# Linear attention and two expert stages on one core: the attention's output made channel-major in column tiles, its turn left out

## The chip, the cores and the metric

The kernel runs on 1 core of one Trainium2 chip. The metric is the device time of one execution in microseconds. An execution of the program before the change took 971.42 us (median of 3 runs, 969.88 to 972.33). The engines are PE (TensorE, the matrix array, with its weight loads shown as PEld), DVE (VectorE), ACT (ScalarE), POOL (GpSimd) and SP (which issues transfers).

## The reference, cut to what matters

Three stages follow each other: a linear attention with complex decays, a gated product of two matrix products, and a layer of eight experts. The change lies in the first.

```python
def _attn_ref(q, k, v, a_re, a_im):          # B, H, S, D = 4, 8, 768, 48
    mag = np.sqrt(a_re * a_re + a_im * a_im)
    scale = np.minimum(mag, 0.999) / (mag + 1e-06)
    a_re_n, a_im_n = (a_re * scale, a_im * scale)
...
    for t in range(S):
        ar, ai = (a_re_n[:, :, t, :, None], a_im_n[:, :, t, :, None])
        new_re = ar * S_re - ai * S_im
        new_im = ar * S_im + ai * S_re
        kv = np.einsum('bhd,bhe->bhde', k[:, :, t], v[:, :, t])
        S_re, S_im = (new_re + kv, new_im)
        y[:, :, t] = np.einsum('bhd,bhde->bhe', q[:, :, t], S_re)

def _moe_ref(x, w_a, w_b, w_out):            # x: 3072 rows of 384 channels, y of all heads
    return (x @ w_a) * (x @ w_b) @ w_out
```

The recurrence is computed in chunks: inside a chunk of 128 positions as masked scores times values, and from chunk to chunk through a state of 48 x 48 numbers per head, complex.

## The kernel before, in words

The sequence of each of the 4 batches is cut in two halves, which makes 8 units, u = 0 to 7. A unit has 3 chunks (j = 0 to 2) of 128 positions. The 8 heads stand in 4 pairs. In the tiles of q and k, the channels of a pair's two heads lie on partitions 0 to 47 and 64 to 111 (`HOFF` is 64, `LANES` 112). For u = 0 and 1, and for the last units, the code is written out; the units between run in a loop over batches. In the slot of unit u, PE does two things in an order written out by hand: the attention of unit u, and the gated products of unit u - 1 and then u.

For each chunk the attention issues on PE:
- `scores(j)`, 16 matmuls, line 390: a head's keys against its queries, 48 rows each, into PSUM banks 5 and 6 (`SC`). It waits for `x_split` of the chunk before, since the chunk's output also lies in bank 5.
- `turn_keys(j, c)`, two times 4 transposes, line 404, which ACT copies to `ktn` (line 663).
- `adds(j)`, 8 matmuls, line 415: the key-value sums. Both heads of a pair are one matmul of 112 x 96, of which only the two diagonal blocks are used. DVE adds them to the state (lines 1118 and 1120), multiplies by the decay and writes `zst` (line 1140).
- `values(j)`: 8 matmuls, line 423, masked scores (`att`, which DVE makes at line 1099) against values, with positions on the output's partitions; and, where a state is carried in (20 of the 24 chunks, all but the first of each batch), 8 more, line 430, the queries against `zst`, added into the same place.
- `turn_values(j)`, line 440: ACT has copied the result to `ysb` (line 669), and three 128 x 128 transposes bring the channels to the partitions.

ACT then makes the high part of x (line 673, `xh`) and DVE the low part (line 1106, `xl`, which sets `x_split`). `up(n, x)`, line 343, multiplies both with the weights, 9 matmuls of 384 columns; ACT copies the results (line 639), POOL multiplies them, and `down(n)`, line 359, makes 3 matmuls of 393 columns.

In the same slot DVE and ACT prepare the decays of unit u + 1 and begin u + 2 (lines 582 to 618 on ACT, 847 to 994 on DVE). All engines run their lists in order. In the slot of unit 0, which has no earlier unit's products to fill in, `warm(n)` issues n matmuls of no use.

Of the kernel before, what the change touches and what calls it, by code (L numbers as in the profile page):

```python
# [14 lines left out]
P = 128  # L15
# [85 lines left out]
def gated_attention(nc, s, con, lg, shared, slots, q_t, k_t, are_t, aim_t, v_t, w_a, w_b, w_out, w9, w1, w2, consts, token_ids, out):  # L101
# [5 lines left out]
    with ExitStack() as ctx:  # L107
# [20 lines left out]
        ysb = sb("ysb", [P, DM])  # L128
# [6 lines left out]
        stages = [t.rearrange("p (k f) -> p k f", k=KC) for t in (x1[:].rearrange("p c e -> p (c e)"), vt[:, 1].rearrange("p c e -> p (c e)"),  # L135
                                                                  qk2[:, 1, 0, 0:KC * F1 // 4], qk2[:, 1, 1, 0:KC * F1 // 4])]
        wt = [asb[:, 0], asb[:, 1], bsb[:, 0], bsb[:, 1], ysb[:], att[:, 0].rearrange("p a t -> p (a t)")[:, 0:DM]]
# [13 lines left out]
        Y, XT = SC, SC  # L151
# [38 lines left out]
        def _(sp):  # L190
# [128 lines left out]
        def _(pe):  # L319
            def slot(b, par):  # L320
# [55 lines left out]
                def scores(j):  # L376

                    if j == 0:
                        pe.wait_ge(s["ld_v"][par], 16 * (b + 1))
# [29 lines left out]
                def adds(j):  # L409

                    pe.wait_ge(s["kt_copied"], 6 * u + 2 * j + 2)
                    pe.wait_ge(s["a_masked"], 6 * u + 2 * j + 2)
                    for c in range(2):
                        for pr in range(PAIRS):
                            mm = pe.matmul(ps[:LANES, UB + c, pr * 2 * D:(pr + 1) * 2 * D], ktn[:, c, pr],
                                           vt[:, par, j, pr * 2 * D:(pr + 1) * 2 * D], start=True, stop=True)
                    mm.then_inc(s["u_ready"], 1)

                def values(j):

# [12 lines left out]
                    mm.then_inc(s["y_ready"], 1)  # L433
                    warm(4)

# [1247 lines left out]
```

## Time and profile before

| | |
|---|---|
| median of 3 runs | 971.42 us (969.88 to 972.33) |
| profiled execution | 975.43 us, of which the span 973.6 us |
| PE busy | 906.8 us, 93% of the span |
| DVE busy | 677.3 us, 70% |
| ACT busy | 377.9 us, 39% |
| POOL busy | 144.9 us, 15% |
| mean granted clock of PE | 0.981 |

The span reaches from the first to the last instruction of the profiled execution; what lies around it is 1.8 us. Units 0 to 7 take the stretch from about 70 to 780 us, some 89 us each; before it weights are prepared, and behind it the experts run. A matmul of f32 appears as two passes in the trace. Matmuls are pipelined, so a single one's duration is longer than the distance from one to the next; the distances are what add up. The idle time that a row shows in brackets is that of its engine just before it, with what ended it.

### The profile page before, as it was taken

What the parts mean: (1) busy time and instruction counts of PE and PEld (TensorE: products, weight loads), DVE (VectorE), ACT (ScalarE), POOL (GpSimd) and SP (SyncE); (2) the same over time, 40 slices, a digit from 0 to 9 for tenths busy, and PEclk for the clock granted to TensorE, in tenths of its full rate; (3) what the DMA queues carried; (4) which work ended last, traced back from release to release, by engine and by line L of the source; (5) the groups of instructions that cost most, each with busy time, mean ns of one, the idle gap of its engine ahead of it and who ended that gap; (6) DMA issues with size and microseconds to landing.
All of it is one profiled execution on the core that took longest, in us unless ns stands there. A gap on an engine that the chain in (4) does not pass through costs nothing. (4 is left out here: it accounts for less than half of the span.)

```text
span 973.6 us, 15991 instructions
## 1 busy us (share of the span) xinstructions
PE 906.8 (93%) x5758; PEld 792.7 (81%) x5758; DVE 677.3 (70%) x1421; ACT 377.9 (39%) x841; POOL 144.9 (15%) x142
## 2 busy tenths in 40 slices
PE   1899899999999999999999999999999993999997
PEld 0598878887887888878878878887888873999997
DVE  5978797788679877967887787879322104875771
ACT  5663145226413532442254144324222223554550
POOL 1000011012101200210111021012101462001001
PEclk9999899999999999999999999999999995999999
DMA  9826522072034205210620352011125414666540
GB/s 239 212 70 191 115 57 51 17 171 66 24 74 116 66 18 134 82 49 18 171 60 24 73 132 58 17 49 50 41 81 185 172 65 151 222 225 226 182 156 26
DMA packets 58901, 100.60 MB, mean 103 GB/s; under 512 B 8934, under 2 KB 50552, under 8 KB 58816
## 3 DMA queue, kind: packets, MB, share of 16 engines
q1 hardware_dynamic: 42576, 76.29, 28.5%
q10 hardware_dynamic: 13680, 18.68, 6.6%
q0 software_dynamic: 2560, 4.51, 1.2%
q8 instruction: 50, 0.82, 0.4%
q14 instruction: 35, 0.29, 0.1%
HBM read 82.32 MB, written 15.77 MB: 101 GB/s over the span
## 5 line engine op out<-in xcount | busy, mean ns | idle before, releaser
L359 PE MATMUL ps<-s_wo,s_gsb 128*128 128x393 f32 x576 | 205.0, 494 | 0.0
L1221 POOL TENSOR_TENSOR s_gsb<-s_asb,s_bsb 128x384 f32<-128x384 f32 x96 | 102.7, 1070 | 675.8 <-ACT s_bsb L639 675.8
L359 PEld LDWEIGHTS ps<-s_wo,s_gsb 128*128 128x128 f32 x576 | 106.5, 190 | 56.0 <-POOL s_gsb L1221 0.3
L343 PE MATMUL ps<-s_xh,s_wah 128*128 128x384 f32 x288 | 85.2, 404 | 1.4 <-ACT s_asb L639 0.9
L639 ACT COPY s_asb<-ps 128x384 f32<-128x384 f32 x96 | 45.7, 476 | 96.1 <-PE ps L343 94.8
L343 PE MATMUL ps<-s_xh,s_wbh 128*128 128x384 f32 x288 | 69.9, 351 | 6.0 <-ACT s_bsb L639 5.7
L1099 DVE TENSOR_TENSOR s_att<-ps,con 128x512 f32<-128x512 f32 x48 | 30.9, 687 | 59.7 <-PE ps L390 59.7
L639 ACT COPY s_bsb<-ps 128x384 f32<-128x384 f32 x96 | 45.5, 474 | 57.4 <-PE ps L343 57.4
L343 PE MATMUL ps<-s_xh,s_wbl 128*128 128x384 f32 x288 | 66.3, 339 | 0.0
L343 PE MATMUL ps<-s_xl,s_wbh 128*128 128x384 f32 x288 | 66.2, 338 | 0.0
L343 PEld LDWEIGHTS ps<-s_xh,s_wah 128*128 128x128 f32 x288 | 50.4, 189 | 19.0 <-ACT s_asb L639 2.9
L343 PE MATMUL ps<-s_xl,s_wah 128*128 128x384 f32 x288 | 65.8, 337 | 0.0
L343 PE MATMUL ps<-s_xh,s_wal 128*128 128x384 f32 x288 | 65.7, 337 | 0.0
L663 ACT COPY s_ktn<-ps 128x448 f32<-128x448 f32 x48 | 25.5, 531 | 82.5 <-PE ps L404 82.5
L343 PEld LDWEIGHTS ps<-s_xh,s_wbh 128*128 128x128 f32 x288 | 49.2, 190 | 10.1 <-ACT s_bsb L639 10.1
L669 ACT COPY s_ysb<-ps 128x384 f32<-128x384 f32 x24 | 11.5, 481 | 113.4 <-PE ps L430 104.7
L343 PEld LDWEIGHTS ps<-s_xl,s_wbh 128*128 128x128 f32 x288 | 51.9, 189 | 0.0
L343 PEld LDWEIGHTS ps<-s_xh,s_wbl 128*128 128x128 f32 x288 | 51.8, 189 | 0.0
L343 PEld LDWEIGHTS ps<-s_xl,s_wah 128*128 128x128 f32 x288 | 51.5, 188 | 0.0
L343 PEld LDWEIGHTS ps<-s_xh,s_wal 128*128 128x128 f32 x288 | 51.4, 188 | 0.0
L390 PE MATMUL ps<-s_qk 48*128 48x128 f32 x384 | 41.3, 292 | 8.8 <-DVE s_xl L1106 8.6
L423 PE MATMUL ps<-s_vt,s_att 128*128 128x48 f32 x384 | 45.8, 272 | 0.0
(241 smaller groups left out, 1951.0 us busy)
## 6 DMA issues: line engine op xcount, KB each, us to landing
s_wo<-in_w_out ACTq DMA_DIRECT2D x95, 192.0 KB, 2.4
s_tp<-in_w SPq DMA_DIRECT2D x8, 1536.0 KB, 6.3
s_gim<-in_w SPq DMA_DIRECT2D x8, 1536.0 KB, 7.3
s_vt<-in_v_t SPq DMA_DIRECT2D x8, 576.0 KB, 6.4
out_rows<-s_x SPq DMA_DIRECT2D x21, 192.0 KB, 3.8
s_gim<-in_aim_t SPq DMA_DIRECT2D x16, 216.0 KB, 3.3
s_gre<-in_are_t SPq DMA_DIRECT2D x16, 216.0 KB, 4.4
s_qk<-in_k_t SPq DMA_DIRECT2D x16, 216.0 KB, 4.0
```

Source lines behind the costliest of these rows:

```text
L343: mm = pe.matmul(ps[:, bank, 0:TG], w_[:, c, f * P:(f + 1) * P], x_[:, of, c], start=(i == 0), stop=(i == len(products) - 1))
L359: mm = pe.matmul(ps[:, DOWN + t, 0:ROW_OUT], gsb[:, n % 2, t * P:(t + 1) * P], wo[:, f % WO_BUFS], start=(f == 0), stop=(f == NF1 - 1))
L390: mm = pe.matmul(ps[:, SC + v, pr * CH:(pr + 1) * CH], lanes(kf, pr, j, v), lanes(qf, pr, j, v), start=(c == 0), stop=(c == 1))
L423: mm = pe.matmul(ps[:, Y, h * D:(h + 1) * D], att[:, h % 2, h // 2], vt[:, par, j, h * D:(h + 1) * D], start=(h == 0), stop=(not carried a ...
L639: act.copy((asb, bsb)[x][:, n % 2], ps[:, (UP_A, UP_B)[x], 0:TG]).then_inc(s["ab_copied"], 1)
L663: act.copy(ktn[:, c].rearrange("p a l -> p (a l)"), ps[:, KT, 0:PAIRS * LANES])\
L669: act.copy(ysb[:], ps[:, Y, 0:DM]).then_inc(s["y_copied"], 1)
L1099: dve.tensor_tensor(att[:, v], ps[:, SC + v].rearrange("p (a t) -> p a t", a=PAIRS), mask, ALU.mult).then_inc(s["a_masked"], 1)
L1221: pool.tensor_tensor(gsb[:, x % 2], asb[:, x % 2], bsb[:, x % 2], ALU.mult).then_inc(s["g_ready"], 1)
```

## The change

The output of a chunk is made with channels on the partitions at once, in 12 blocks of 32 channels. Block n goes to the 32 partitions of quarter n % 4 and to columns n // 4 * 128. Each block is a matmul with 32 weight columns, taken from the values or from `zst`, and 128 moving columns, taken from `att` or the queries. Every third block has channels of two heads; for the values it takes two matmuls, with 16 zero columns in each. The tile of values therefore grows from 96 to 112 columns a pair, the 16 between the heads being set to zero once by POOL, and v is loaded in two transfers. `ORDER` gives the order of the blocks: four at a time, one in each quarter. The carried blocks run in three rounds: single heads (48 rows), mixed (112 rows), single heads again; between the first and the second PE waits for its own matmuls (`y_half`). The key-value sums become one matmul of 48 x 48 per head, on columns 0 to 47 or 64 to 111 of the array. They wait for `z_ready`, which the carried terms did before. The turn, the tile `ysb`, ACT's copies to it, and 8 of the warming matmuls behind each turn are gone.

```diff
-                sp.dma_start(vt[:, par].rearrange("p c e -> p (c e)"), pick(v_t, u)).then_inc(s["ld_v"][par], 16)
+                src = pick(v_t, u).rearrange("p (n v e) -> p n v e", v=2, e=D)
+                for v in range(2):
+                    dst = vt[:, par].rearrange("p c (a l) -> p (c a) l", l=LANES)[:, :, HOFF * v:HOFF * v + D]
+                    sp.dma_start(dst, src[:, :, v]).then_inc(s["ld_v"][par], 16)
...
+        ORDER = ((0, 4, 8), (5, 1, 9), (2, 10, 6), (3, 7, 11))
...
+                    if par == 1 or j > 0:
+                        pe.wait_ge(s["z_ready"], 2 * (2 * CU - 1) * b + 2 * (CU * par + j))
                     for c in range(2):
                         for pr in range(PAIRS):
-                            mm = pe.matmul(ps[:LANES, UB + c, pr * 2 * D:(pr + 1) * 2 * D], ktn[:, c, pr],
-                                           vt[:, par, j, pr * 2 * D:(pr + 1) * 2 * D], start=True, stop=True)
+                            heads = vt[:, par, j, pr * LANES:(pr + 1) * LANES]
+                            for v in range(2):
+                                own = slice(HOFF * v, HOFF * v + D)
+                                mm = pe.matmul(ps[own, UB + c, (2 * pr + v) * D:(2 * pr + v + 1) * D], ktn[:, c, pr, own], heads[:, own],
+                                               start=True, stop=True, tile_position=(0, HOFF * v))
...
-                    for h in range(H):
-                        mm = pe.matmul(ps[:, Y, h * D:(h + 1) * D], att[:, h % 2, h // 2],
-                                       vt[:, par, j, h * D:(h + 1) * D], start=(h == 0),
-                                       stop=(not carried and h == H - 1), skip_group_check=True)
+                    for x in range(3):
+                        for quad in range(4):
+                            n = ORDER[quad][x]
+                            heads = vt[:, par, j, n // 3 * LANES:(n // 3 + 1) * LANES]
+                            for v in ((0, 1) if mixed(n) else (n % 3 // 2,)):
+                                first = QUAD + D // 3 * v if mixed(n) else (HOFF + D // 3) * v
+                                mm = pe.matmul(block(n), heads[:, first:first + QUAD], att[:, v, n // 3], start=(x == 0),
+                                               stop=(not carried and x == 2), skip_group_check=True, tile_position=(0, n % 4 * QUAD))
                     if carried:
-                        pe.wait_ge(s["z_ready"], 2 * (2 * CU - 1) * b + 2 * (CU * par + j))
-                        for c, t in enumerate((q, qi)):
-                            for pr in range(PAIRS):
-                                mm = pe.matmul(ps[:, Y, pr * 2 * D:(pr + 1) * 2 * D], lanes(t, pr, j),
-                                               zst[:LANES, c, pr], start=False,
-                                               stop=(c == 1 and pr == PAIRS - 1), skip_group_check=True)
+                        for x in range(3):
+                            if x == 1:
+                                mm.then_inc(s["y_half"], 1)
+                                pe.wait_ge(s["y_half"], (2 * CU - 1) * b + CU * par + j)
+                            for c, t in enumerate((q, qi)):
+                                for quad in range(4):
+                                    n = ORDER[quad][x]
+                                    pr, v = n // 3, None if mixed(n) else n % 3 // 2
+                                    rows = slice(0, LANES) if v is None else slice(HOFF * v, HOFF * v + D)
+                                    mm = pe.matmul(block(n), zst[rows, c, pr, n % 3 * QUAD:(n % 3 + 1) * QUAD], lanes(t, pr, j, v), start=False,
+                                                   stop=(c == 1 and x == 2), skip_group_check=True,
+                                                   tile_position=(rows.start, n % 4 * QUAD))
...
-                    at_least("xt_ready", CU * u + j)
-                    act.copy(ysb[:], ps[:, Y, 0:DM]).then_inc(s["y_copied"], 1)
-
-                def high_part(j):
-                    act.wait_ge(s["xt_ready"], CU * u + j + 1)
```

How the order of PE's instructions changes is seen in chunk 1 of unit 1. Before, from the values to the products behind the turn, with the semaphores that an instruction waits for:

```order
L415 MATMUL ps<-s_vt,s_ktn 112x96 [waits a_masked,kt_copied]
L415 MATMUL ps<-s_vt,s_ktn 112x96 x7
L423 MATMUL ps<-s_vt,s_att 128x48 x8
L430 MATMUL ps<-s_zst,s_qk 128x96 [waits z_ready]
L430 MATMUL ps<-s_zst,s_qk 128x96 x3
L430 MATMUL ps<-s_zst,s_gim 128x96 x4
L343 MATMUL ps<-s_xh,s_wah 128x384 [waits ab_copied]
L343 MATMUL ps<-s_xh,s_wah 128x384 x2
L343 MATMUL ps<-s_xl,s_wah 128x384 x3
L343 MATMUL ps<-s_xh,s_wal 128x384 x3
L440 MATMUL ps<-con,s_ysb 128x128 [waits y_copied]
L440 MATMUL ps<-con,s_ysb 128x128 x2
```

After, at the same place, lines counted in the changed kernel (448 the values, 460 the carried blocks, 347 the products):

```order
L426 MATMUL ps<-s_vt,s_ktn 48x48 [waits z_ready,a_masked,kt_copied]
L426 MATMUL ps<-s_vt,s_ktn 48x48 x15
L448 MATMUL ps<-s_att,s_vt 32x128 x16
L460 MATMUL ps<-s_qk,s_zst 32x128 x4
L460 MATMUL ps<-s_gim,s_zst 32x128 x4
L460 MATMUL ps<-s_qk,s_zst 32x128 [waits y_half]
L460 MATMUL ps<-s_qk,s_zst 32x128 x3
L460 MATMUL ps<-s_gim,s_zst 32x128 x4
L460 MATMUL ps<-s_qk,s_zst 32x128 x4
L460 MATMUL ps<-s_gim,s_zst 32x128 x4
L347 MATMUL ps<-s_xh,s_wah 128x384 [waits ab_copied]
L347 MATMUL ps<-s_xh,s_wah 128x384 x2
```

The turn between the products has gone, and the products now follow on the carried blocks without a wait for ACT. The values are twice as many matmuls, the carried terms three times as many, with one wait among them.

On ACT, in chunk 0 of unit 1, the copy to `ysb` stood ahead of the high part of x:

```order
L603 ACTIVATE s_gim<-s_gim 128x384 [waits av]
L669 COPY s_ysb<-ps 128x384 [waits xt_ready,y_ready]
L673 CAST s_xh<-ps 128x3x128 [waits xt_ready]
L601 ACTIVATE s_gim<-s_tp,con 128x384 [waits mag]
L603 ACTIVATE s_gim<-s_gim 128x384 [waits av]
L639 COPY s_asb<-ps 128x384 [waits up_a,g_ready]
L663 COPY s_ktn<-ps 128x448 [waits u_ready,kt_ready]
L639 COPY s_bsb<-ps 128x384 [waits up_b]
```

After (684 is the high part, 679 the copy of the keys, 655 that of the products, 617 and 619 the decays' inverse):

```order
L619 ACTIVATE s_gim<-s_gim 128x384 [waits av]
L684 CAST s_xh<-ps 128x3x128 [waits y_ready]
L617 ACTIVATE s_gim<-s_tp,con 128x384 [waits mag]
L619 ACTIVATE s_gim<-s_gim 128x384 [waits av]
L655 COPY s_asb<-ps 128x384 [waits up_a,g_ready]
L679 COPY s_ktn<-ps 128x448 [waits u_ready,kt_ready]
L655 COPY s_bsb<-ps 128x384 [waits up_b]
```

The high part now waits for PE's matmuls themselves (`y_ready`), and one copy and one turn fewer lie before it.

## Rows read from the trace of the kernel before

**Rows 1.** The page, part 1: busy us, share of the span, instructions.
```profile
PE 906.8 (93%) x5758; PEld 792.7 (81%) x5758; DVE 677.3 (70%) x1421; ACT 377.9 (39%) x841; POOL 144.9 (15%) x142
```

**Rows 2.** Stretches: us, busy of PE, PEld, DVE, ACT, POOL, clock, DMA share, GB/s.
```profile
...
425.50:514.50 89.00, 85.92 (x546) 73.18 (x545) 72.91 (x154) 34.62 (x88) 12.74 (x12) 1.00 0.30 74
...
692.00:780.00 88.00, 88.00 (x572) 76.79 (x572) 20.80 (x57) 20.10 (x55) 19.05 (x19) 1.00 0.36 124
```

**Rows 3.** PE in order of time, unit 4: start, us, instruction, passes, idle before.
```profile
...
436.23 2.21 PE L359 MATMUL ps<-s_wo,s_gsb 128*128 128x393 f32 x6
...
438.28 0.49 PE L440 MATMUL ps<-con,s_ysb 128*128 128x128 f32 x3
...
438.52 0.77 PE L343 MATMUL ps<-s_xh,s_wah 128*128 128x384 f32 x3
...
440.28 0.49 PE L390 MATMUL ps<-s_qk 48*128 48x128 f32 x4
...
440.61 0.39 PE L390 MATMUL ps<-s_gim 48*128 48x128 f32 x4
...
440.83 0.39 PE L390 MATMUL ps<-s_qk 48*128 48x128 f32 x4
...
446.67 1.72 PE L415 MATMUL ps<-s_vt,s_ktn 128*112 128x96 f32 x16
...
448.23 1.91 PE L423 MATMUL ps<-s_vt,s_att 128*128 128x48 f32 x16
...
449.98 1.10 PE L430 MATMUL ps<-s_zst,s_qk 112*128 112x96 f32 x8
...
451.75 0.77 PE L343 MATMUL ps<-s_xh,s_wah 128*128 128x384 f32 x3
...
456.51 0.49 PE L390 MATMUL ps<-s_qk 48*128 48x128 f32 x4 [1.05 <-DVE s_xl L1106]
...
```

**Rows 4.** DVE in order of time, the same unit.
```profile
...
439.39 0.56 DVE L1106 TENSOR_TENSOR s_xl<-ps,s_xh 128x384 fp32r<-128x384 f32 x1 [0.84 <-ACT s_xh L673]
...
452.07 1.14 DVE L1140 TENSOR_TENSOR s_zst<-s_tp 48x384 f32<-48x384 f32 x2 [0.89 <-PE ps L430]
...
455.82 0.56 DVE L1106 TENSOR_TENSOR s_xl<-ps,s_xh 128x384 fp32r<-128x384 f32 x1
...
464.67 1.14 DVE L1120 TENSOR_TENSOR s_wst<-ps,s_zst 48x384 f32<-48x384 f32 x2 [2.06 <-PE ps L415]
...
470.90 0.56 DVE L1106 TENSOR_TENSOR s_xl<-ps,s_xh 128x384 fp32r<-128x384 f32 x1 [0.44 <-ACT s_xh L673]
...
```

**Rows 5.** DVE in order of time, chunk 0 of unit 5.
```profile
...
526.49 1.14 DVE L1140 TENSOR_TENSOR s_zst<-s_tp 48x384 f32<-48x384 f32 x2 [1.12 <-PE ps L430]
...
529.34 0.56 DVE L1106 TENSOR_TENSOR s_xl<-ps,s_xh 128x384 fp32r<-128x384 f32 x1 [1.71 <-ACT s_xh L673]
...
```

**Rows 6.** PE in order of time, later in unit 4.
```profile
...
494.13 0.79 PE L343 MATMUL ps<-s_xh,s_wah 128*128 128x384 f32 x3 [0.43 <-ACT s_asb L639]
...
```

**Rows 7.** PE in order of time, unit 0; then stretches as in rows 2.
```profile
...
100.18 0.67 PE L390 MATMUL ps<-s_qk 48*128 48x128 f32 x4 [2.24 <-DVE s_xl L1106]
...
100.63 0.65 PE L390 MATMUL ps<-s_gim 48*128 48x128 f32 x4
...
101.06 0.65 PE L390 MATMUL ps<-s_qk 48*128 48x128 f32 x4
...
97.00:101.00 4.00, 1.76 (x14) 1.44 (x14) 2.98 (x8) 0.06 (x1) 0.00 (x0) 0.92 0.00 0
...
455.00:458.00 3.00, 1.95 (x29) 1.64 (x29) 1.35 (x3) 0.58 (x2) 1.00 (x1) 1.00 0.21 66
...
```

**Rows 8.** DMA issues (KB, us to landing); SP and DVE in order of time.
```profile
...
s_vt<-in_v_t SPq DMA_DIRECT2D x8, 576.0 KB, 6.4
...
479.96 1.89 SPq L228 DMA_DIRECT2D s_gg<-s_gg  x2
...
488.76 0.36 DVE L1135 TENSOR_TENSOR s_tp<-s_wst,s_gg 112x192 f32<-112x192 f32 x1 [0.33 <-DVE s_tp L940]
...
```

More of the change, by code:

```diff
@@ L134, in gated_attention @@
         empty = gsb[:].rearrange("p n t -> p (n t)")[:, 0:ROW]
-        stages = [t.rearrange("p (k f) -> p k f", k=KC) for t in (x1[:].rearrange("p c e -> p (c e)"), vt[:, 1].rearrange("p c e -> p (c e)"),
+        stages = [t.rearrange("p (k f) -> p k f", k=KC) for t in (x1[:].rearrange("p c e -> p (c e)"), vt[:, 1].rearrange("p c e -> p (c e)")[:, 0:KC * F1 // 4],
                                                                   qk2[:, 1, 0, 0:KC * F1 // 4], qk2[:, 1, 1, 0:KC * F1 // 4])]
-        wt = [asb[:, 0], asb[:, 1], bsb[:, 0], bsb[:, 1], ysb[:], att[:, 0].rearrange("p a t -> p (a t)")[:, 0:DM]]
+        wt = [asb[:, 0], asb[:, 1], bsb[:, 0], bsb[:, 1]] + [att[:, x].rearrange("p a t -> p (a t)")[:, 0:DM] for x in range(2)]
         minus = sb("minus", [P, P], F32R)
@@ L378, in scores @@
                     if j == 0:
-                        pe.wait_ge(s["ld_v"][par], 16 * (b + 1))
+                        pe.wait_ge(s["ld_v"][par], 32 * (b + 1))
+                        if static and u < 2:
+                            pe.wait_ge(s["v_pads"], u + 1)
                     at_least("x_split", CU * u + j)
@@ new lines, in mixed @@
+                    def mixed(n):
+                        return n % 3 == 1
+                    for x in range(3):
[6 more added lines that the diff above has]
+                                               stop=(not carried and x == 2), skip_group_check=True, tile_position=(0, n % 4 * QUAD))
@@ L433, in values @@
                     mm.then_inc(s["y_ready"], 1)
                     warm(4)
-                def turn_values(j):
-                    pe.wait_ge(s["y_copied"], CU * u + j + 1)
-                    for c in range(KC):
-                        mm = pe.transpose(ps[:, XT, c * P:(c + 1) * P], ysb[:, c * P:(c + 1) * P], ident)
-                    mm.then_inc(s["xt_ready"], 1)
-                    warm(8)
                 def ranks(batch):
@@ L495, in slot @@
                 up(3, 1)
-                if has_att:
-                    turn_values(2)
                 down(2)
@@ L664, in keys, with high_part @@
                        .then_inc(s["kt_copied"], 1)
[L666 removed]
+                def high_part(j):
                     act.wait_ge(s["y_ready"], CU * u + j + 1)
[L668 to L672 removed]
                     act.copy(xh[:, par, :, j * CH:(j + 1) * CH],
@@ L698, in slot @@
                 if has_att:
-                    values(0)
                     high_part(0)
@@ L708, in slot @@
                     keys(1, 1)
-                    values(1)
                 gate(2, 0)
@@ L718, in slot @@
                 gate(3, 0)
-                if has_att:
-                    values(2)
                 gate(3, 1)
@@ L1248, in _ @@
             pool.memset(gim[:, :, :, PAIR3], 0.0).then_inc(s["pads_ready"], 1)
+            for par in range(2):
+                if par == 1:
+                    pool.wait_ge(s["wt_turned"], NF1)
+                pool.memset(vt[:, par].rearrange("p c (a l) -> p (c a) l", l=LANES)[:, :, D:HOFF], 0.0).then_inc(s["v_pads"], 1)
             pool.wait_ge(s["st_init"], 16 * (TILE // P))
@@ L1620, in build @@
             sq1 mag2 y0 mag r0 prodd sq2 norm2 nr0 q_made k_made dv av
-            a_ready a_masked kt_ready kt_copied u_ready u_added z_ready y_ready y_copied xt_ready xt_copied
+            a_ready a_masked kt_ready kt_copied u_ready u_added z_ready y_half y_ready v_pads xt_copied
             up_a up_b ab_copied g_ready down_done o_copied lg_copied
```

13 lines of the change are left out of this document (5 added, 8 removed).

## The prediction

> **What bounds the kernel now.** I read the page's busy times first. TensorE (PE) works 906.8 us of a 973.6 us span, 93% [rows 1]: most of what the others do is hidden behind it. A view cut by units shows where it is not: a middle unit keeps PE busy 85.92 of 89.00 us and VectorE (DVE) 72.91, while unit 7, which prepares no later unit, keeps PE busy 88.00 of 88.00 and DVE only 20.80 [rows 2]. So the last unit is pure PE, and in units 1 to 6 DVE is a close second. The order in time of one even unit shows how they interlock [rows 3, 4]. PE waits 1.05 us at the scores of chunk 2 for DVE's low part of x, line 1106 [rows 3], and DVE in turn has waited 0.89 us at line 1140 for PE's carried terms [rows 4]. What the change saves on PE therefore counts only as far as DVE can follow.
>
> **What one pass costs.** Every f32 matmul shows as two passes (16 for the 8 of line 415). Sixteen passes of line 423, 128 weight columns and 48 moving ones, take 449.98 - 448.23 = 1.75 us, 0.109 each. The 16 of line 430 also have 128 weight columns but 96 moving ones and take 451.75 - 449.98 = 1.77, 0.111 each. Line 415, 112 weight columns, takes 448.23 - 446.67 = 1.56, 0.0975 each [rows 3]. Twice the moving columns cost almost nothing and fewer weight columns cost less, so these stages are bound by the weight load, about 0.86 ns a column, with the stream hidden under it. A stream alone is seen in line 359: 6 passes of 393 columns in 2.05 us, 0.34 each, 0.87 ns a column [rows 3]. So a pass costs the longer of the two: 128 moving columns 0.11 us, 48 columns 0.042, 32 weight columns (0.028) hidden.
>
> The scores show what disjoint parts of the array do: two heads on rows 0 to 47 and 64 to 111, 128 columns each, take 0.22 us for 4 passes (440.61 to 440.83), 0.055 on average [rows 3]. That is two tiles at a time, by rows. No row shows tiles by columns; this is the unknown of the change.
>
> The Trainium skill, "TensorE: Matmul & The Clock Gate" (Part 3, The mechanism), says that a weight load overlaps running matmuls only where their row groups differ, and the column tiles of a 128-row matmul share theirs. By that rule the passes would come one after the other, as in rival 2. The trace disagrees for the full array: line 430 hides 48 more moving columns than line 423 under loads on the same rows, at 0.002 us a pass.
>
> **The change on PE, per chunk.**
> Now, carried: sums 1.56, values 1.75, carried terms 1.77, turn 438.52 - 438.28 = 0.24; together 5.32 us [rows 3]. Not carried (4 of the 24 chunks): 1.56 + 1.75 + 0.24 = 3.55.
> After, with tiles side by side:
> - Sums: 16 matmuls, 32 passes of 48 by 48 on two tiles: 16 x 0.042 = 0.67.
> - Values: 16 matmuls, since the 4 mixed blocks take two; 8 passes on each of four tiles: 8 x 0.109 = 0.87.
> - Carried: 24 matmuls in three rounds, 12 passes on each tile: 12 x 0.109 = 1.31.
> - Changes of tile shape. The first four passes of the scores take 440.61 - 440.28 = 0.33 us where the next take 0.22 [rows 3]; the 0.11 is the least that a change costs, and with as much again behind the last passes it is 0.22. I take 0.15 each, nearer to the row. There are six in a carried chunk, three otherwise: 0.90 and 0.45. The wait for y_half, PE on its own matmuls, adds the rest of a pass's latency, for which no row stands alone: at least nothing, at most the 0.22 once more; I take 0.2.
> Sum: 0.67 + 0.87 + 1.31 + 1.10 = 3.95 carried, a saving of 1.37; not carried 0.67 + 0.87 + 0.45 = 1.99, a saving of 1.56. Over 20 and 4 chunks PE would be relieved of 34 us.
>
> **How much of that counts.**
> - Even units (2, 4, 6), chunk 0: the low part waits 0.84 us for the high part [rows 4]. The turn and the copy to ysb leave that chain, so x_split comes 0.84 earlier. Where the scores are held by x_split they start 456.51 - 455.82 = 0.69 us after the low part does; here they start 440.28 - 439.39 = 0.89 after it [rows 3, 4], so PE is late by 0.20 now. It would be ready 1.56 earlier, but is held to 0.84 + 0.20 = 1.04. ACT's 24 copies cost nothing otherwise: ACT has room.
> - Odd units (1, 3, 5), chunk 0: DVE waited 1.12 and 1.71 us here [rows 5], more than 1.37, so PE's saving counts whole.
> - Chunk 1: DVE waited 0.89 for the carried terms and then runs to the low part without another wait [rows 4]; only 0.89 of the saving counts. PE's wait of 1.05 grows by 1.37 - 0.89 to about 1.5.
> - Chunk 2: DVE's sum waits 2.06 for line 415, which comes 1.56 - 0.67 - 0.15 = 0.74 sooner, and the low part's 0.44 also goes [rows 4]: DVE gains 1.18. Later in the unit PE waits 0.43 for ACT [rows 6], whose list holds there the squares and inverses of DVE's decays, so PE's 1.37 is held to about 1.1.
> Even units 1.04 + 0.89 + 1.1 = 3.0, odd ones 1.37 + 0.89 + 1.1 = 3.4, three of each: 19.2. Unit 7 is all PE: 3 x 1.37 = 4.1. Unit 0 counts zero: with no products to do, PE waits there for DVE already (2.24 us) [rows 7]. Together 23.3 us.
>
> **What should cost nothing.** v arrives as two transfers of 128 x 12 pieces of 192 bytes instead of one. It lands now in 6.4 us [rows 8] and is issued at the end of unit u's values for unit u + 2, so more than a unit of 89 us ahead; ten times as slow would still be hidden. Behind it on SP stand the stores and line 228's totals, issued at 479.96 and read by DVE at 488.76 [rows 8]: SP may lose some 5 us before anyone waits; beyond that each microsecond would be lost in each unit. The sums now wait for z_ready before they start, but the state they wait for is written in the chunk before (at 452.07 for chunk 2, whose scores start at 456.51 [rows 3, 4]). POOL's two memsets lie ahead of unit 0.
>
> **The forecast.** The profiled execution took 975.4 us, its span 973.6; less 23.3 that is 952.1. It is 4.0 us longer than the median of the runs, 971.4, and the same saving from that gives **948 us**.
>
> **Rivals.**
> 1. *Tiles overlap in part.* If passes come every 0.0377 us on average, 112 x 0.0377 + 1.10 = 5.32, the whole gain is gone; the forecast rests on (0.67 + 0.87 + 1.31)/112 = 0.0254. Halfway, 0.031, a carried chunk saves 0.7 and a unit about 2: 16 us less, **956**. For it: no row has four tiles. The Trainium skill, "TensorE: Matmul & The Clock Gate" (Measured speedup vs the span model), gives 2.38 times for three column tiles; an estimate from that page, 0.79 of the full rate, would put the passes at 0.032 and the time beside this rival. No run here shows it yet.
> 2. *Column tiles do not overlap (slower).* Then a carried chunk takes 32 x 0.042 + 80 x 0.109 + 1.10 = 11.2 us, 5.8 more than now, and the others 1.7 more: 20 x 5.8 + 4 x 1.7 = 123, **1094**. Nothing hides it, PE being the bound. Against it: the scores' tiles do overlap.
> 3. *Passes come no closer than the scores' 0.055 us (slower).* 112 x 0.055 + 1.10 = 7.26, 1.94 more than now, and 64 x 0.055 + 0.45 = 3.97 in the others, 0.42 more; DVE's chain is pushed by as much: 20 x 1.94 + 4 x 0.42 = 40.5, **1012**. This is the closest spacing that any row shows, and it decides from 0.0377 on. Against it: 0.055 is two tiles of 0.11, each bound by its own load or stream, not by the issue of instructions.
> 4. *The clock falls in the grown waits.* Around the wait of 2.24 us in unit 0 the mean granted clock is 0.92 of 2.4 GHz, so the lower level, 1.2 GHz, was in force for a part; around the wait of 1.05 us it stays 1.00 [rows 7]. The new waits of about 1.0 and 1.5 us lie between. If it falls once in every second unit, its scores take 8 x (0.43 - 0.22) = 1.7 us longer (four passes there take 101.06 - 100.63 = 0.43 [rows 7]): with the turns behind them perhaps 2.5 us in four units, 10 of the 23.3, **958**. In unit 0 three times eight warming matmuls go too, and its waits grow to 3 us and more; DVE sets the pace there, so I count nothing, with up to 3 us of loss.
>
> **Chances.** Forecast 0.62 (its own range 940 to 957), rival 1 0.12, rival 2 0.05, rival 3 0.12, rival 4 0.09. The lower end is PE's whole relief, if DVE held nothing of it back: 971.4 - 34 = 937; I take 938. Upward the range reaches over rivals 1 and 4 to no change at all, 976; the slower cases and the outermost of the others, about 2 in 10, stay outside. A measurement of this kernel can tell about 0.3% from no change, 2.9 us. Faster: 0.62 and most of rivals 1 and 4, 0.79; same 0.04; slower 0.17.
>
> **What the next profile would show.** Right, if the lines of values and carried terms take about 0.9 and 1.3 us plus gaps, four matmuls starting together; if line 1106's waits for ACT vanish, and PE's waits before the scores of chunks 1 and 2 of even units grow to about 1 and 1.5 us; and if unit 7 is shorter by 4 us. Wrong, if the values take over 1.8 us a chunk (rivals 2, 3), if the granted clock leaves 1.00 in units 1 to 6 (4), or if DVE waits for the totals behind the transfers of v. The sum would be off by its gaps if a change of shape costs much more than 0.15 us: at 0.38 nothing is left.

## The result and the profile after

The changed kernel takes 957.70 us (median of 4 runs, 952.77 to 959.21) against 970.83 (median of 4) for the kernel before: 0.9855 of its time, 95% interval 0.9815 to 0.9894. The sign and the range of the prediction held, but 13.1 us were gained where the sum had 23.3, and the time lies just outside the 940 to 957 of the forecast itself. The profiled execution took 952.77 us, its span 950.9. All medians here are of fast executions: one alone was slow, at 960.09 us in the run with POOL's product shortened, and that run's median is of the other five.

The page of the changed kernel, its span and busy times, and the transfers of v; they answer to [rows 1, 8].

```profile
span 950.9 us, 18594 instructions
PE 865.6 (91%) x7070; PEld 728.7 (77%) x7070; DVE 681.6 (72%) x1421; ACT 366.0 (38%) x817; POOL 147.8 (16%) x144
...
s_vt<-in_v_t SPq DMA_DIRECT2D x16, 288.0 KB, 7.0
```

PE has 906.8 - 865.6 = 41.2 us less to do (forecast 34, without the 24 warming matmuls of unit 0 that went too), with more and smaller passes. The transfers of v land in 7.0 us each, not far from the 6.4 of the one before.

Two stretches of the changed kernel, units 4 and 7, with the columns of [rows 2]:

```profile
417.50:503.50 86.00, 80.95 (x696) 65.60 (x696) 73.86 (x154) 33.28 (x85) 13.24 (x12) 1.00 0.36 77
677.00:762.00 85.00, 84.63 (x762) 69.88 (x762) 20.68 (x57) 19.01 (x53) 20.01 (x20) 1.00 0.38 130
```

Unit 4 takes 86.0 us in place of 89.0. The 3.0 us are what the forecast had for an even unit, but by another sum: PE's work in it fell by 85.92 - 80.95 = 5.0 us (forecast 3 x 1.37 = 4.1), and 2.0 of it (forecast 1.1) turned into waiting. Unit 7 is still all PE.

PE in order of time, chunk 1 of unit 4, to be held against [rows 3]: the change's own instructions, then the next scores.

```profile
436.79 0.93 PE L426 MATMUL ps<-s_vt,s_ktn 128*48 128x48 f32 x32
437.65 1.12 PE L448 MATMUL ps<-s_att,s_vt 128*32 128x128 f32 x32
438.69 0.42 PE L460 MATMUL ps<-s_qk,s_zst 48*32 48x128 f32 x8
438.94 0.40 PE L460 MATMUL ps<-s_gim,s_zst 48*32 48x128 f32 x8
439.42 0.42 PE L460 MATMUL ps<-s_qk,s_zst 112*32 112x128 f32 x8
439.67 0.40 PE L460 MATMUL ps<-s_gim,s_zst 112*32 112x128 f32 x8
440.00 0.42 PE L460 MATMUL ps<-s_qk,s_zst 48*32 48x128 f32 x8
440.24 0.40 PE L460 MATMUL ps<-s_gim,s_zst 48*32 48x128 f32 x8
440.57 0.79 PE L347 MATMUL ps<-s_xh,s_wah 128*128 128x384 f32 x3
...
445.67 0.49 PE L396 MATMUL ps<-s_qk 48*128 48x128 f32 x4 [1.70 <-DVE s_xl L1113]
```

The start of one line to that of the next is its price: sums 0.86, values 1.04, carried terms 1.88, together 3.78 us (forecast 3.95, before 5.32). The column tiles do run side by side. The last row is PE's wait before the third scores, 1.70 us where it was 1.05 (forecast about 1.5).

DVE and ACT in the same unit, where [rows 4, 6] were read; the last row is PE's. Behind them stand the rows of ACT's and PE's waits there in the kernel before:

```profile
441.23 1.14 DVE L1147 TENSOR_TENSOR s_zst<-s_tp 48x384 f32<-48x384 f32 x2
...
453.14 1.14 DVE L1127 TENSOR_TENSOR s_wst<-ps,s_zst 48x384 f32<-48x384 f32 x2 [1.35 <-PE ps L426]
...
458.49 1.25 DVE L914 TENSOR_TENSOR s_tp<-s_gim 128x288 f32<-128x288 f32 x1
459.78 0.56 DVE L1113 TENSOR_TENSOR s_xl<-ps,s_xh 128x384 fp32r<-128x384 f32 x1
...
471.43 0.52 ACT L625 ACTIVATE s_gre<-s_tp 128x384 f32<-128x384 f32 x1 [4.48 <-DVEq L948]
...
472.78 0.79 PE L347 MATMUL ps<-s_xh,s_wbh 128*128 128x384 f32 x3 [1.25 <-ACT s_bsb L655]
```

```profile
482.58 0.52 ACT L609 ACTIVATE s_gre<-s_tp 128x384 f32<-128x384 f32 x1 [3.27 <-DVEq L941]
...
489.88 0.79 PE L343 MATMUL ps<-s_xh,s_wbh 128*128 128x384 f32 x3 [0.56 <-ACT s_bsb L639]
```

DVE's waits for the carried terms (0.89) and for the high part (0.44) are gone, as forecast. But others grew: ACT's squares wait 4.48 us for DVE (3.27 before), ACT's copies stand behind the squares, and PE waits 1.25 us for a copy (0.56 before). Over the whole execution (the view of PE's waits: total, count, longest), after and then before:

```profile
PE ps L396 <- DVE s_xl L1113: 19.5, 11, 4.2
...
PE ps L347 <- ACT s_bsb L655: 12.3, 14, 1.3
```

```profile
PE ps L390 <- DVE s_xl L1106: 8.6, 8, 2.2
PE ps L343 <- ACT s_bsb L639: 5.7, 7, 2.4
```

So 17.5 us of PE's relief went into these two, where the sum held back 34 - 23.3 = 10.7. Of the growth of 10.9 us in the first, 5.3 stand in unit 0 (3.38 and 4.17 us for 2.24), for which nothing was counted. Two candidates for the missing gain stood in this profile: DVE's row L914, 1.25 us long in front of the third low part (**theory 1**: DVE gives the tail of a unit back), and the clock (**theory 2**: rival 4). Stretches with their clock, as above, of unit 0 [rows 7] and around two of the longer waits:

```profile
96.80:107.00 10.20, 8.21 (x66) 7.41 (x68) 5.82 (x11) 1.06 (x2) 0.00 (x0) 0.50 0.07 17
...
355.00:359.60 4.60, 2.92 (x29) 2.60 (x29) 3.22 (x9) 1.44 (x4) 1.22 (x1) 1.00 0.14 43
359.60:363.00 3.40, 3.40 (x24) 2.85 (x23) 1.59 (x3) 0.53 (x1) 0.00 (x0) 0.50 0.02 5
530.00:533.70 3.70, 2.01 (x23) 1.70 (x23) 2.60 (x4) 0.99 (x4) 1.22 (x1) 1.00 0.17 53
533.70:537.10 3.40, 3.40 (x26) 2.93 (x24) 1.33 (x3) 0.37 (x1) 0.00 (x0) 0.50 0.02 5
```

In units 3 and 5 the granted clock leaves 2.4 GHz for 1.2 (0.50) right behind the wait of 1.7 us ahead of the third scores. The profiled execution of before shows no such row in units 1 to 6.

### The profile page after: what moved, and what is told of

Its sections match the earlier page's. It is cut to its first block and busy times, and to the rows that moved or that the text cites. A ratio compares the mean times of both kernels' runs of the same rounds, so it can differ in the third digit from the quotient of the medians.

```text
span 950.9 us, 18594 instructions
## 1 busy us (share of the span) xinstructions
PE 865.6 (91%) x7070; PEld 728.7 (77%) x7070; DVE 681.6 (72%) x1421; ACT 366.0 (38%) x817; POOL 147.8 (16%) x144
## 5 line engine op out<-in xcount | busy, mean ns | idle before, releaser
L1228 POOL TENSOR_TENSOR s_gsb<-s_asb,s_bsb 128x384 f32<-128x384 f32 x96 | 105.1, 1095 | 600.1 <-ACT s_bsb L655 600.1
L347 PE MATMUL ps<-s_xh,s_wah 128*128 128x384 f32 x288 | 87.2, 411 | 3.8 <-DVE s_xl L1113 2.7
L347 PE MATMUL ps<-s_xh,s_wbh 128*128 128x384 f32 x288 | 69.2, 349 | 12.3 <-ACT s_bsb L655 12.3
L396 PE MATMUL ps<-s_qk 48*128 48x128 f32 x384 | 43.2, 303 | 19.8 <-DVE s_xl L1113 19.5
L396 PEld LDWEIGHTS ps<-s_qk 48*128 48x128 f32 x384 | 32.0, 202 | 29.5 <-issue 16.3
L1409 PE MATMUL eps<-e_w2h,e_hh 128*128 128x384 f32 x128 | 43.4, 339 | 0.0
```

Of the source, the lines that this page charges most:

```text
L347: mm = pe.matmul(ps[:, bank, 0:TG], w_[:, c, f * P:(f + 1) * P], x_[:, of, c], start=(i == 0), stop=(i == len(products) - 1))
L396: mm = pe.matmul(ps[:, SC + v, pr * CH:(pr + 1) * CH], lanes(kf, pr, j, v), lanes(qf, pr, j, v), start=(c == 0), stop=(c == 1))
L1228: pool.tensor_tensor(gsb[:, x % 2], asb[:, x % 2], bsb[:, x % 2], ALU.mult).then_inc(s["g_ready"], 1)
L1409: mm = pe.matmul(ps[:, Y2 + t, 0:DM], h_[:, f, t * P:(t + 1) * P], w_[:, par, f], start=(f == 0 and i == 0), stop=(f == NF2 - 1 and i == 2))
```

## The experiments

**The changed kernel again.**

> The changed kernel itself once more, as the control of the three beside it: 953 to 959 us, 0.982 to 0.989 of the kernel before. If the profiled execution's start (the first scores 2.8 us earlier than in the kernel before) belongs to the change, it is there again; if it was chance, the first scores stand elsewhere.

957.27 us, 0.9859 of before (0.9839 to 0.9880); the profiled execution took 951.35. Its first scores stand at 67.44 us; before had them at 66.50 and the first profile of the changed kernel at 63.67. The 2.8 us at the start were not the change's. This execution kept the full clock in units 1 to 6, so its rows can be set beside those of before (PE in order of time, starts of the scores and of the experts' first matmul):

| us | unit 1 | unit 4 | its chunk 1 | chunk 2 | unit 5 | unit 7 | experts |
|---|---|---|---|---|---|---|---|
| before | 158.67 | 425.87 | 440.28 | 456.51 | 514.76 | 691.83 | 818.97 |
| changed | 159.08 | 417.90 | 430.59 | 445.95 | 503.89 | 675.77 | 798.50 |

Chunk 0 of unit 4 gained 1.72 us, chunk 1 0.87, the third chunk with the rest of the unit 0.31. Unit 4 is not typical in chunk 0: PE of the kernel before idled 0.62 us there (at 428.55, for nothing that the profile shows), in this unit alone; chunk 0 of units 2 and 6 gained 0.95 and 1.26, of the odd units 1.62, 1.62 and 1.99 (unit 1, where PE of the kernel before idled 0.42 us for ACT). Added up over units 1 to 6, chunk 0 gave 9.2 us (forecast 7.2), chunk 1 5.3 (5.3), the third chunk with the rest 2.0 (6.6). Units 1 to 6 together gained 533.16 - 516.69 = 16.5, unit 7 4.4: 20.9 us.

What a fall costs is read from the two executions of the changed kernel, PE in order of time: the third scores of unit 3 and the first of unit 4, in the first profile:

```profile
358.53 0.49 PE L396 MATMUL ps<-s_qk 48*128 48x128 f32 x4 [1.68 <-DVE s_xl L1113]
...
417.61 0.49 PE L396 MATMUL ps<-s_qk 48*128 48x128 f32 x4
```

and in this one:

```profile
360.59 0.48 PE L396 MATMUL ps<-s_qk 48*128 48x128 f32 x3 [1.68 <-DVE s_xl L1113]
...
417.90 0.49 PE L396 MATMUL ps<-s_qk 48*128 48x128 f32 x4
```

59.08 us with the fall, 57.31 without: 1.8 us. The same wait of 1.68 us stands ahead of both, so it makes a fall possible and not certain.

**Fillers in the waits.** Ahead of the second and third scores:

```diff
-                    at_least("x_split", CU * u + j)
                     at_least("u_added", 2 * (CU * u + j))
+                    for i in range((0, 4, 8)[j]):
+                        pe.matmul(ps[:, KT, 0:TG], wah[:, i % KC, 0:P], wah[:, i % KC, 0:TG], start=True, stop=True)
+                    at_least("x_split", CU * u + j)
...
                     mm.then_inc(s["y_ready"], 1)
-                    warm(4)
+                    warm(12)
```

> The changed kernel with matmuls that nobody reads (0.17 us each) put where TensorE waits for s_xl: four ahead of a unit's second scores, eight ahead of its third, and eight more behind each values stage of unit 0. Clock theory: the waits that grew there (0.75 and 1.7 us) bring the granted clock down; without the falls in units 3 and 5 (1.2 and 1.4 us) and with unit 0's shortened (1.4 us) the time comes to 952 to 955 us against some 957.5 for the changed kernel. Rival: the falls come whether the waits are filled or not, and the time stays within 1 us, or rises by what the fillers run past the wait.

954.86 us, ratio 0.9834 (0.9807 to 0.9860), not to be told from the control's. The fillers ran past the wait in odd units. So the second try has none in the second chunk of odd units and none in unit 7:

```diff
-                    for i in range((0, 4, 8)[j]):
+                    for i in range(0 if static and u == NU - 1 else (0, 4 * (1 - par), 8)[j]):
```

> As the run with fillers, but only where the trace of that run shows a wait long enough for them: four ahead of the second scores in even units alone, eight ahead of the third, none in unit 7, and unit 0 as there. There the fillers ran 0.7 us past the wait in each odd unit and in unit 7 (4 us in all). Clock theory: with the mean clock at 0.982 to 0.986 and nothing run past, 949 to 952 us against 957.3 of the changed kernel. Rival, that the clock costs next to nothing in the timed executions: 955 us or more.

952.73 us, ratio 0.9814 (0.9789 to 0.9839): 4.5 us less than the control (the intervals touch), just above the 949 to 952 that theory 2 named. The mean granted clock of the timed executions (medians) is 0.974 for the changed kernel, 0.981 here and 0.987 for the kernel before. In the profile, unit 0 takes 2.8 us less than the control's, and units 1 to 7 go in step with it, units 1 to 6 at full clock in both. So theory 2 holds for a part, but the 4.5 us are not split between unit 0 and the falls behind it.

**POOL's product cut short.**

```diff
-                pool.tensor_tensor(gsb[:, x % 2], asb[:, x % 2], bsb[:, x % 2], ALU.mult).then_inc(s["g_ready"], 1)
+                part = slice(0, 32 if x == 3 else TG)
+                pool.tensor_tensor(gsb[:, x % 2, part], asb[:, x % 2, part], bsb[:, x % 2, part], ALU.mult).then_inc(s["g_ready"], 1)
```

> The changed kernel with POOL's product of a unit's last column block (the one that starts beside DVE's s_tp L914) cut to 32 of 384 columns; the other 352 columns are left out, so that unit's last down products use old numbers. Theory that DVE's row stands still while POOL's product runs: L914's long row (1.25 us) goes back to 0.46, the rows behind it start 0.8 us earlier in units 1 to 6, and the time falls by some 3 to 5 us to 952 to 955 us. Rival, that the length of that row has another source (an instruction's place in the program, a load): it stays 1.25 us and the time stays at 957 us.

952.66 us, ratio 0.9802 (0.9766 to 0.9838), 4.6 us below the control, with a clock of 0.973, which is the control's. In the changed kernel the product of unit 4 stands so in POOL's order of time:

```profile
458.38 1.05 POOL L1228 TENSOR_TENSOR s_gsb<-s_asb,s_bsb 128x384 f32<-128x384 f32 x1 [12.59 <-ACT s_bsb L655]
```

and all DVE rows of line 914 in it (shortest, median and longest in ns), behind those of the same line in the kernel before, are

```profile
L907 DVE TENSOR_TENSOR s_tp<-s_gim x24: 452/452/459, 33.5 to 650.6; 128x288 f32<-128x288 f32 x24
...
L914 DVE TENSOR_TENSOR s_tp<-s_gim x24: 447/459/1256, 33.4 to 635.9; 128x288 f32<-128x288 f32 x24
```

With the product cut short they are

```profile
L914 DVE TENSOR_TENSOR s_tp<-s_gim x24: 449/452/508, 33.7 to 629.1; 128x288 f32<-128x288 f32 x24
```

The long rows (one in each of units 1 to 6) are gone, and each of these units is 0.5 to 0.9 us shorter than the control's, 4.8 us in all. In the changed kernel L914 starts at 458.49, 0.11 us behind the product, and ends at 459.74, 0.31 behind its end. In the kernel before, the product ran from 470.40 to 471.40, beside DVE's wait of 0.44 us and the low part at 470.90 [rows 4], which reads PSUM and keeps its 0.56 us. The Trainium skill, "SBUF — State Buffer" (SBUF: two separate sides), says that a DVE operation with two SBUF inputs and a GpSimd operation that reads SBUF lock each other out for a whole instruction; the trace agrees, at 0.8 us an encounter. Theory 1 is shown for these 4.8 us.

**DVE and ACT in another order.** Nothing added or left out:

```diff
                 added(0)
-                state(0)
                 low_part(0)
+                state(0)
...
                 state(1)
+                low_part(1)
                 prep("first_gates")
                 prep("pair_products")
-                low_part(1)
                 masked(2)
                 prep("pair_sums")
-                added(2)
                 prep("next_pairs", 1)
                 prep("next_pairs", 2)
-                low_part(2)
                 prep("next_pairs", 3)
+                added(2)
+                low_part(2)
...
-                gate(2, 0)
                 if has_att:
                     high_part(1)
+                gate(2, 0)
```

> The changed kernel with the work of DVE and ACT put in another order, nothing added or left out: low_part(0) ahead of state(0), low_part(1) right behind state(1), added(2) and low_part(2) behind the third next_pairs, and ACT's high_part(1) ahead of gate(2, 0). Theory that the missing gain stands in waits for DVE: TensorE's waits on s_xl (19.5 us) and on s_bsb (12.3 us) mostly vanish, the time falls to 930 to 942 us. Rival, that TensorE's own work or the clock took it: the waits move elsewhere or the rows get longer, and the time stays above 950 us.

927.65 us, 0.9552 of before (0.9531 to 0.9573), below the 930 to 942 that were named, with a clock of 0.983. PE's waits, as above:

```profile
PE ps L396 <- DVE s_xl L1113: 4.7, 2, 3.7
PE ps L347 <- ACT s_bsb L655: 3.3, 6, 0.6
```

The scores' waits on s_xl fell from 19.5 to 4.7 us (the two left are in unit 0) and those on s_bsb from 12.3 to 3.3. The same order in the kernel before:

> The kernel before (values not channel-major) with the same new order of DVE's and ACT's work as the run that came to 927.7 us. Theory that waits for DVE hid the change's worth: the kernel before has less to gain from the order (its TensorE waited 8.6 us on s_xl and 6.6 us on s_asb and s_bsb), it comes to 953 to 962 us, and the change is then worth 25 to 34 us in this order in place of 13.5. Rival, that the order helps both alike by 43 us and the change is worth 13 us in either: 938 to 943 us.

952.82 us, ratio 0.9818 (0.9793 to 0.9843), at the edge of the 953 to 962 of the theory. The change is worth 952.82 - 927.65 = 25.2 us in this order and 13.5 in the old one. Waits for DVE and ACT hid a part of the rest; the table behind the next runs shows how much.

**Which part gives what.** The sums alone, in the kernel before; then the values alone, in the changed kernel:

```diff
-                            mm = pe.matmul(ps[:LANES, UB + c, pr * 2 * D:(pr + 1) * 2 * D], ktn[:, c, pr],
-                                           vt[:, par, j, pr * 2 * D:(pr + 1) * 2 * D], start=True, stop=True)
+                            for v in range(2):
+                                own = slice(HOFF * v, HOFF * v + D)
+                                head = slice((2 * pr + v) * D, (2 * pr + v + 1) * D)
+                                mm = pe.matmul(ps[own, UB + c, head], ktn[:, c, pr, own], vt[:, par, j, head],
+                                               start=True, stop=True, tile_position=(0, HOFF * v))
```

```diff
-                            for v in range(2):
-                                own = slice(HOFF * v, HOFF * v + D)
-                                mm = pe.matmul(ps[own, UB + c, (2 * pr + v) * D:(2 * pr + v + 1) * D], ktn[:, c, pr, own], heads[:, own],
-                                               start=True, stop=True, tile_position=(0, HOFF * v))
+                            mm = pe.matmul(ps[:LANES, UB + c, pr * LANES:(pr + 1) * LANES], ktn[:, c, pr], heads, start=True, stop=True)
...
-                        more = ps[p, UB:UB + 2, 0:DM].rearrange("p c (a e) -> p c a e", a=PAIRS)[:, :, :, v * D:(v + 1) * D]
+                        more = ps[p, UB:UB + 2, 0:PAIRS * LANES].rearrange("p c (a e) -> p c a e", a=PAIRS)[:, :, :, p]
```

> The kernel before with one part of the change alone: the key-value sums per head in column tiles of 64; values, carried terms and their turn as before. The rows give 1.56 us for the sums before and 0.86 us after: 0.7 us a chunk. If TensorE is what counts in the first two chunks and DVE's start in the third, 0.7 us in each of 20 chunks less what POOL's product takes back in the third: 958 to 963 us. Rival, that the gain of the whole change is that of the sums and the channel-major values give nothing: 956 to 958 us; the other rival, that it is all of the values: 968 us or more.

957.32 us, ratio 0.9859 (0.9832 to 0.9886), the rival's time: by it the values would give nothing.

> The changed kernel (old order of DVE and ACT) with the key-value sums as in the kernel before, eight matmuls on the full array; v's padding makes them 112 columns in place of 96, of which 16 are nobody's. If the two parts of the change add up (13.5 us for both, 13.5 us for the sums alone), the channel-major values and carried terms give nothing here: 969 to 973 us. By the rows between the run with the sums alone and the changed kernel (7.7 us from the first scores to the last) it is 962 to 965 us where the clock stays as in the kernel before (0.987), and more where it falls.

963.95 us, ratio 0.9907 (0.9888 to 0.9926): the values do give 7.7 us. So in the timed executions 13.5 and 7.7 make 13.5 together. The mean clock is 0.985 with the sums alone, 0.982 with the values alone and 0.974 with both. The sums in the new order:

> The kernel before in the new order of DVE's and ACT's work (952.8 us without more) with the sums alone in column tiles. In the old order the sums gave 13.5 us, the values 7.7 and both together 13.5. If the parts fail to add up there because waits for DVE and the clock take the rest, they add up here: 0.7 us in each of 21 chunks of units 1 to 7 is 14.7 us, so 937 to 940 us, and the values give the other 10 to 12 us to 927.7. Rival, that the two parts get in each other's way on TensorE itself: the sums alone come within 4 us of both, 928 to 932 us.

947.33 us, ratio 0.9767 (0.9742 to 0.9791): 5.5 us where 13 to 16 were expected. Both theories missed, and the puzzle that they were to solve lies in the timed executions alone. The profiled ones, all at full clock in units 1 to 6, stand in this table: where unit 1's first scores and the experts' first matmul start, the time between, what is gained in it, and the gain of the timed medians.

| order | kernel | unit 1 | experts | between | gain | timed gain |
|---|---|---|---|---|---|---|
| old | before | 158.67 | 818.97 | 660.30 | | |
| old | sums alone | 154.60 | 802.80 | 648.20 | 12.1 | 13.5 |
| old | values alone | 160.36 | 811.52 | 651.16 | 9.1 | 7.7 |
| old | both (the control) | 159.08 | 798.50 | 639.42 | 20.9 | 13.5 |
| new | before | 151.79 | 797.79 | 646.00 | | |
| new | sums alone | 151.84 | 792.33 | 640.49 | 5.5 | 5.5 |
| new | both | 155.81 | 776.61 | 620.80 | 25.2 | 25.2 |

There the two parts do add up in the old order, 12.1 and 9.1 to 20.9, and in the new order the rows give what the timed executions give. Of the 25.2 - 13.5 = 11.7 us that the old order hid, some 4.3 stand in the rows, as waits for DVE and ACT and as DVE's time beside POOL; the other 7.4 are missing in the timed executions alone, beside a clock of 0.974.

Why the sums alone gave so little in the new order shows in a stretch of unit 4, from the third scores to DVE's state of the third chunk, in the kernel before in the new order,

```profile
441.60:472.30 30.70, 30.70 (x195) 26.34 (x194) 29.08 (x73) 9.43 (x27) 4.30 (x4) 1.00 0.61 142
```

and with the sums:

```profile
438.40:470.00 31.60, 31.60 (x217) 26.57 (x217) 29.96 (x73) 9.46 (x27) 4.25 (x4) 1.00 0.56 138
```

DVE is busy for all but 1.6 us of either (29.08 of 30.70, 29.96 of 31.60), with no wait above 0.33 us, and with the sums the stretch is 0.9 us longer, though PE has less to do in it. The two executions differ there by POOL's products: in the second, line 910 (line 907 of the kernel before) takes 1.25 us beside one, in the first it takes 0.45. First the one, then the other, with PE's first wait behind the longer row:

```profile
455.07 0.45 DVE L907 TENSOR_TENSOR s_tp<-s_gim 128x288 f32<-128x288 f32 x1
...
451.86 1.25 DVE L910 TENSOR_TENSOR s_tp<-s_gim 128x288 f32<-128x288 f32 x1
...
471.18 0.79 PE L343 MATMUL ps<-s_xh,s_wbh 128*128 128x384 f32 x3 [0.56 <-ACT s_bsb L642]
```

In the kernel before in the new order PE has no wait in the tail of unit 4 (30.70 of 30.70 busy): both engines are full there. With the sums PE waits 0.56 and 0.45 us for ACT's copies, which stand behind squares that wait for DVE: the tail is now DVE's. What the sums give in the first two chunks (1.4 us in unit 4, 7.8 in units 1 to 6) the tail takes back in part (0.96, and 3.9 in the six).

**Carried terms on 112 rows.** With the new order; the wait on y_half is left out with its signal:

```diff
-                            if x == 1:
-                                mm.then_inc(s["y_half"], 1)
-                                pe.wait_ge(s["y_half"], (2 * CU - 1) * b + CU * par + j)
...
-                                    mm = pe.matmul(block(n), zst[rows, c, pr, n % 3 * QUAD:(n % 3 + 1) * QUAD], lanes(t, pr, j, v), start=False,
+                                    mm = pe.matmul(block(n), zst[:LANES, c, pr, n % 3 * QUAD:(n % 3 + 1) * QUAD], lanes(t, pr, j), start=False,
...
-                                                   tile_position=(rows.start, n % 4 * QUAD))
+                                                   tile_position=(0, n % 4 * QUAD))
```

> The run with the new order, and all 24 carried matmuls of a chunk on rows 0 to 111 (the blocks of zst that are not a head's own are zero from the start), so that the wait on y_half and the changes between 48 and 112 rows are gone; the count of matmuls and the result stay. Theory that these cost what the rows show (carried part 1.88 us, of which six groups at the 0.24 us between two groups of one shape are 1.44 us): 0.3 to 0.45 us in each of 20 carried chunks, 919 to 923 us. Rival, that TensorE only waits the longer elsewhere: 926 to 928 us.

923.75 us, ratio 0.9513 (0.9491 to 0.9536), 3.9 below the new order alone, just above the 919 to 923 that were expected. PE in order of time, from the third chunk of unit 4:

```profile
435.94 1.12 PE L448 MATMUL ps<-s_att,s_vt 128*32 128x128 f32 x32
436.83 0.44 PE L456 MATMUL ps<-s_qk,s_zst 112*32 112x128 f32 x8
437.06 0.44 PE L456 MATMUL ps<-s_gim,s_zst 112*32 112x128 f32 x8
...
437.93 0.44 PE L456 MATMUL ps<-s_gim,s_zst 112*32 112x128 f32 x8
438.30 0.80 PE L347 MATMUL ps<-s_xh,s_wbh 128*128 128x384 f32 x3
```

Without a change of rows the values take 0.89 us and the carried terms 1.47 in place of 1.04 and 1.88: 0.56 us a chunk, of which the kernel gets 0.2. Unit 7, which is all PE, gets 1.7 for its three chunks; in the even units DVE holds it back: PE's wait for s_xl ahead of the next products, in units 2 and 4, grew from 0.31 to 1.17 us. Last, this kernel with fillers in unit 0 alone:

```diff
+                    at_least("u_added", 2 * (CU * u + j))
+                    if j == 2:
+                        warm(16)
                     at_least("x_split", CU * u + j)
-                    at_least("u_added", 2 * (CU * u + j))
...
-                    warm(4)
+                    warm((12, 12, 30)[j])
```

> The run with the new order and the carried terms on 112 rows, with matmuls that nobody reads in unit 0 alone, where its rows still show waits of 4.3 and 5.2 us for s_xl. Clock theory: the unit's stretches at 1.2 GHz go, as between the two runs with and without fillers (2.8 us by the start of unit 1), and the time comes to 919.5 to 922 us against 923.8. Rival: the falls in unit 0 do not count in the timed executions: 923 to 925 us.

924.34 us, ratio 0.9511 (0.9492 to 0.9531): no difference, the rival was right. In the profile unit 0 takes 1.75 us less; the time from the experts' first matmul to the end is 1.8 us longer in that same execution, so a gain of this size is not to be seen.

**One tile after another.** In the new order (927.65 us), the values' two loops are exchanged:

```diff
-                    for x in range(3):
-                        for quad in range(4):
+                    for quad in range(4):
+                        for x in range(3):
```

> The run with the new order (927.7 us), with the values' matmuls one column tile after another (four in a row to one tile) in place of one to each tile in turn; the same matmuls and the same sums. Theory that passes run side by side only where neighbours in the program go to different tiles: 32 records of 0.11 us behind each other, 3.5 us in place of 1.04, 2.4 us more in each of 24 chunks, some of it in waits of unit 0: 975 to 987 us. Rival, that each tile has a queue of its own and neighbours do not matter: 927 to 929 us.

945.59 us, ratio 0.9722 (0.9698 to 0.9747): 17.9 us slower, between the two forecasts. PE in order of time:

```profile
449.01 2.46 PE L448 MATMUL ps<-s_att,s_vt 128*32 128x128 f32 x32
451.40 0.42 PE L460 MATMUL ps<-s_qk,s_zst 48*32 48x128 f32 x8
```

The same 32 passes take 2.39 us, 0.075 each, in place of 1.04: more than a pass's share of four tiles (0.028 in the 0.89 us above), less than the 0.11 at which the theory had them one after the other. The order of the program decides how far column tiles run together. Where in the sequence the overlap comes from is not resolved.

## Why the prediction was right, and where its size was off

- **What a pass costs** was right: values 0.89 and carried 1.32 + 0.15 us where no change of rows disturbs them (forecast 0.87 and 1.31 with 0.15 a change). The sums were taken too low (0.67, or 0.82 with one change, for 0.86) and the changes with y_half too high (1.10, where 3.78 - 0.86 - 0.87 - 1.31 = 0.74 is left), so that the total of 3.95 for 3.78 came out of errors that cancel in part. Rivals 1 to 3 fell with these rows: they had 4.6 us a chunk and more (112 x 0.031 + 1.10 for the nearest). The rule of the Trainium skill that the prediction named ("TensorE: Matmul & The Clock Gate", Part 3) does not hold here: tiles of the same rows ran side by side, at 0.028 us a pass.
- **Chunk 0** gave more than forecast, 9.2 us for 7.2 in units 1 to 6. 1.04 of it is PE's idle time in units 1 and 4 of the profile before, and PE's saving, which counts whole in the odd units as forecast, was 5.32 - 3.78 = 1.54 and not 1.37. **Chunk 1** gave what was forecast (0.87 for 0.89 in unit 4), **unit 7** 4.4 for 4.1.
- **Chunk 2 and the tail** is the step that failed, "PE's 1.37 is held to about 1.1": 0.31 us in unit 4, and 2.0 for 6.6 in the six units. That DVE gains 1.18 there was worked out from waits alone. The sums did come 0.69 sooner after the scores and the 0.44 did go, but this wait was the place in which POOL's product ran. Without it the product met L914, which stood 0.8 us longer. The cut product shows it: it gives 4.8 us in units 1 to 6, and 6.6 - 2.0 = 4.6 were missing.
- **The whole** in the executions profiled at full clock is thus 20.9 us from unit 1 on, against 23.3: what chunk 2 lacked came back in part from chunk 0, 1.04 us of it by chance.
- **The clock**, rival 4, is the candidate for what is left, 20.9 to 13.5, and showed the sign that the prediction named for it (below 1.00 in units 3 and 5 of the first profile). The falls follow the longer waits before the third scores, cost 1.6 to 1.8 us each and come in some executions only; filling the waits and unit 0 gave 4.5 us back. In the new order, where these waits are gone, rows and timed executions agree. The control's timed executions, at 0.974, lie 5.9 us above its profiled one, at 0.980. Where in them the clock fell has no trace, so that the rest is the clock's is argued and not shown; and unit 0 alone, in the last version, gave nothing. That 957.70 stands beside the 958 of rival 4 is luck: its 10 us were four falls of 2.5 us with chunk 2 at full gain.
- **The difference of the two profiled executions** first seen, 22.7 us, agreed with the sum by chance: 2.8 of it was the start, before had 1.7 us of waits in its experts' stage, and two falls of the clock went the other way.
- **What should cost nothing** cost nothing that a row shows: SP issues the totals' transfer at 469.71 in the profile after and DVE reads them at 477.61.

## What to carry to other kernels

When an operation gets shorter on the engine that bounds a kernel, re-read the other engines' order at once: here the same change was worth 13.5 us in the order tuned for the old kernel and 25.2 in one fitted to the new, and the order itself, which costs nothing, 30 us (18 in the kernel before). A wait that goes away may have been the place in which a third engine did its work unnoticed, so ask what will run beside the instruction that moves up. Before puzzling over timed gains that do not add up, add up the same stretch in the profiles. Column tiles of an f32 matmul paid most where neighbours in the program go to different tiles and the rows do not change between groups.

## What the runs showed of the hardware beyond that

- A change to or from tiles of 48 rows cost PE 0.1 to 0.15 us even where nothing waits: 439.67 to 440.00 is 0.33 us for a group that takes 0.22 to 0.25 within a shape, and values (128 rows) followed by 48 rows take 1.04 where values followed by 112 rows take 0.89.
- Column tiles that share their rows ran side by side: 32 passes of 32 weight and 128 moving columns in 0.89 us, 0.028 each, where a pass with 128 weight columns takes 0.11 [rows 3].
- DVE's rows with both inputs in SBUF stood 0.7 to 0.8 us longer beside a POOL product of 1.0 us (line 914 1.25 for 0.46 us, line 946 1.16 for 0.47); those that read PSUM and SBUF did not (line 1106 of the kernel before, 0.56).
- A lower mean granted clock need not show in the time: the versions with 112 rows, without and with fillers in unit 0, have 0.981 and 0.986 and take 923.75 and 924.34 us.
